# Projection y and second token layer by tiles of tokens, in products of 512 columns

**Profiler page.** How to read it: one execution, slowest core, us unless ns; L and a number is a source line. 1 busy time by engine, 2 the same in 40 slices (tenths; PEclk the granted TensorE clock), 3 DMA queues, 4 the chain that set the end, 5 groups by cost and what they waited for, 6 DMA issues and landing times.

```text
span 642.8 us, 12134 instructions
## 1 busy us (share of the span) xinstructions
PE 631.8 (98%) x4203; PEld 578.5 (90%) x4203; DVE 439.6 (68%) x1079; ACT 300.7 (47%) x738; POOL 141.6 (22%) x238
## 2 busy tenths in 40 slices
PE   8799999999999999999999999999999999999997
PEld 7689999889998999988999999888899889898886
DVE  5787898777876878767473656776757775755534
ACT  6866356443573344753356234453344453333421
POOL 4461327531134312353009400000000000000000
PEclk9999999999999999999999999999999999999999
DMA  8946344487344873446620364332452422522412
GB/s 218 236 75 141 84 120 124 122 182 143 91 124 132 177 138 90 113 134 168 153 68 2 112 159 139 102 128 66 134 170 90 154 76 67 163 66 67 163 34 99
DMA packets 190876, 77.53 MB, mean 121 GB/s; under 512 B 127328, under 2 KB 177056, under 8 KB 190816
## 3 DMA queue, kind: packets, MB, share of 16 engines
q1 hardware_dynamic: 190816, 76.76, 45.0%
HBM read 55.49 MB, written 21.23 MB: 119 GB/s over the span
## 4 chain that ended last, share of the span: by engine, by line
PE 94%; SPq 2%; DVE 1%; issue 1%; DMA 1%; ACT 0%; POOL 0%; DVEq 0%; ACTq 0%; POOLq 0%
PE ps L1344 69%; PE ps L1456 13%; PE ps L1394 5%; PE ps L1426 3%; SPq L515 2%; PE ps L1525 1%; PE ps L1404 1%; PE ps L1368 1%; PE ps L1444 1%; PE ps L1350 1%; PE ps L1471 0%; PE ps L1470 0%; DMA att<-in_q_dram 0%; DMA out_dram<-front 0%; DVE front L1243 0%
## 5 line engine op out<-in xcount | busy, mean ns | idle before, releaser
L1344 PE MATMUL ps<-arena 128*128 128x512 f32 (+2 forms) x2052 | 387.3, 341 | 0.0
L1344 PEld LDWEIGHTS ps<-arena 128*128 128x128 f32 x2052 | 329.5, 188 | 30.3
L1344 PE MATMUL ps<-att_r,arena 128*128 128x384 f32 x504 | 101.5, 336 | 0.0
L1344 PEld LDWEIGHTS ps<-att_r,arena 128*128 128x128 f32 x504 | 90.0, 188 | 7.0
L1456 PE MATMUL ps<-arena 128*128 128x288 f32 (+1 forms) x560 | 89.4, 316 | 0.0
L1456 PEld LDWEIGHTS ps<-arena 128*128 128x128 f32 x560 | 80.4, 188 | 4.1
L707 POOL TENSOR_SCALAR att<-att,rinv 128x128 f32<-128x128 f32 x144 | 53.8, 393 | 109.5 <-DVE rinv L1045 109.5
L806 ACT ACTIVATE att<-att,nmax 128x128 f32<-128x128 f32 x144 | 55.9, 390 | 27.5 <-DVE nmax L1034 27.2
L917 ACT ACTIVATE xT<-ps 128x384 f32<-128x384 f32 x54 | 26.5, 491 | 55.8 <-PE ps L1344 55.8
L1219 DVE TENSOR_TENSOR arena<-front,arena 128x1792 fp32r<-128x1792 f32 x16 | 32.4, 2025 | 19.6 <-ACT arena L909 19.5
L1034 DVE CUSTOM_DVE_ANT_0 att<-ps,mask 128x128 f32<-128x128 f32 x144 | 33.1, 286 | 12.1 <-PE ps L1394 7.9
(11 more groups left out here) (115 smaller groups left out, 690.6 us busy)
## 6 DMA issues: line engine op xcount, KB each, us to landing
front<-in_moe_w_ch_dram SPq DMA_DIRECT2D x18, 512.0 KB, 4.8
prob_blocks<-att SPq DMA_DIRECT2D x27, 256.0 KB, 2.3
att<-prob_blocks SPq DMA_DIRECT2D x108, 64.0 KB, 2.0
u_scratch<-uy SPq DMA_DIRECT2D x16, 288.0 KB, 2.7
front<-in_moe_w_ch_dram SPq DMA_DIRECT2D x18, 256.0 KB, 2.8
front<-in_moe_w_ch_dram SPq DMA_DIRECT2D x36, 128.0 KB, 3.2
early<-u_rows SPq DMA_DIRECT2D x18, 256.0 KB, 5.8
att<-in_v_dram SPq DMA_DIRECT2D x16, 256.0 KB, 3.4
```

The lines of the kernel that those rows point to most:

```text
L1344: ins = pe.matmul(dst, w[a], x[c], start=first and n == 0, stop=last and n == 2, skip_group_check=True)
```

**Timings so far.**

| | before |
|---|---|
| median of 3 runs | 641.67 us |
| the profiled execution's own time | 644.6 us |
| its span | 642.8 us |
| TensorE busy | 631.8 us, 98% |
| VectorE busy | 439.6 us, 68% |
| ScalarE busy | 300.7 us, 47% |
| GpSimd busy | 141.6 us, 22% |
| share of TensorE in the chain that ended last | 94% |
| TensorE's records | 4203 |
| mean granted TensorE clock | 0.996 |

**Task.**

```python
# q, k, v: (4, 8, 576, 64); d_model 512; w_in 512x1024; w_out 512x512; w_tok1 576x256; w_tok2 256x576; w_ch1 512x1536; w_ch2 1536x512
scores = where(0 <= query - key < 64, scale * q @ k.T, -1e9)
x = softmax(scores) @ v                       # (4, 576, 512), heads side by side
h = maximum(x @ w_in, 0.0)
u, v = h[..., :512], h[..., 512:]
v_n = (v - mean(v)) / sqrt(var(v) + 1e-06)
v_s = einsum('ts,bsd->btd', w_spatial, v_n) + b_spatial[None, :, None]
y = (u * v_s) @ w_out
h = maximum(y.transpose(0, 2, 1) @ w_tok1, 0.0) @ w_tok2
u2 = y + h.transpose(0, 2, 1)
out = u2 + maximum(u2 @ w_ch1, 0.0) @ w_ch2
```

**Patch.** y is computed by tiles of tokens: the gated values are the operand that is held, w_out streams, and a product has 512 columns. So y comes out with tokens on partitions, and the transposes of y are gone. The second token layer is turned in the same way. The tail of y (64 tokens) holds the high and the low part side by side in one 128-column operand, kept in xtail; the lower half of the result is copied by ScalarE and added by VectorE. y is kept in rows (y_rows), which are stored in rows as they are; VectorE's turn of 32x32 blocks now makes the copy for the channel layers. Attention times values uses two column tiles of 64 queries per pair of heads only where two such blocks stand next to each other in TensorE's list; elsewhere it is one matmul of 128 columns per pair of heads. The lists of passes of all engines are laid out anew. The core of the diff (the other lists, and semaphores that follow from these parts, are left out):

```diff
...
     LOOP_PE = (
-        "g00 S0 S1 + g10 + S2 S3 g20 + g30 + g01 + g11 + g21 + g31 + y00 S4 V0 V1 + y10 + y20 + y30 + y01 S5 V2 "
-        "t0 S6 + y11 + y21 + y31 + S7 t1 V3 t2 t3 t4 S8 V4 a0 a1 a2 v0 a3 a4 V5 V6 + v1 + b00 b10 b20 b30 b01 V7 "
-        "V8 b11 b21 b31 v2 + v3 + v4 + u00 + u10 + u20 + u30 + u01 + u11 + u21 + u31 +").split()
+        "S0 S1 g00 + g10 + S2 S3 g20 + g30 + g01 + g11 + g21 + g31 + y0 S4 V0 V1 + y1 + S5 y2 S6 V2 + y3 + S7 V3 "
+        "y4 + S8 V4 a0 a1 a2 a3 a4 v0 V5 V6 + v1 + b0 b1 b2 b3 V7 V8 b4 v2 + v3 + v4 + u00 + u10 + u20 + u30 + "
+        "u01 + u11 + u21 + u31 +").split()
     EPILOGUE_PE = (
-        "g00 + g10 + g20 + g30 + g01 + g11 + g21 + g31 + y00 + y10 + y20 + y30 + y01 + t0 t1 y11 + y21 + y31 + a0 "
...
+    COLUMN_TILES = {e[:3] for n, e in enumerate(PE_ORDER) if e[0] == "V" and "V" in (PE_ORDER[n - 1][0], PE_ORDER[n + 1][0])}
...
+        gate_row = gate[:, :, :].rearrange("p s n -> p (s n)")
+        y_rows = [uy[:, t * DM:(t + 1) * DM] for t in range(NT - 1)] + [gate_row[0:TAIL, 0:DM]]
+        turn_at = [early[:, START["t1"] - START["w_out"] + t * DM:START["t1"] - START["w_out"] + (t + 1) * DM] for t in range(NT - 1)]
+        turn_at.append(gate_row[TAIL:P, 0:DM])
+        assert (NT - 1) * DM <= SIZES["t1"] and (NT - 1) * DM <= KD * S and DM <= 2 * HALF
 
...
+        def u_tiles(x):
+
+            m, h = halved(x)
+            first = m * S + h * HALF
+            return [t for t in range(NT - 1) if t * DM < first + HALF and first < (t + 1) * DM]
...
-                if kind == "st":
-                    for h in range(2):
-                        sp.wait_ge(*unit_free(("b", b, 10 * x + h)))
-                    sp.dma_start(u2_dram[:, x, b * S:(b + 1) * S], uy3[:, x, :]).then_inc(u2_stored[x], 16)
+                if kind == "sr":
+                    sp.wait_ge(*unit_free(("b", b, x)))
+                    sp.dma_start(rows_dram[b * S + x * P:b * S + x * P + rows(x), :], y_rows[x]).then_inc(rows_stored[x], 16)
...
-                if kind == "sr":
-                    sp.wait_ge(u2_turned, KD * b + x + 1)
-                    for i in range(4):
-                        sp.dma_start(rows_dram[b * S:(b + 1) * S, x * P + 32 * i:x * P + 32 * i + 32].rearrange("(j p) n -> p j n", p=32),
-                                     turn_at[x][32 * i:32 * i + 32, :].rearrange("p (j n) -> p j n", n=32)).then_inc(rows_stored[x], 16)
+                if kind == "st":
+                    sp.wait_ge(u2_turned, U2_TURNED["ut", b, x])
+                    for i in range(rows(x) // 32):
+                        at = b * S + x * P + 32 * i
+                        sp.dma_start(u2_dram[:, at:at + 32].rearrange("(j c) n -> c j n", c=32),
+                                     turn_at[x][32 * i:32 * i + 32, :].rearrange("c (j n) -> c j n", n=32)).then_inc(u2_stored[x], 16)
...
             def relu_u(b, x):
                 m, h = halved(x)
                 if b > 0:
-                    act.wait_ge(u2_stored[m], 16 * b)
-                    act.wait_ge(u2_turned, KD * (b - 1) + m + 1)
+                    for t in u_tiles(x):
+                        act.wait_ge(rows_stored[t], 16 * b)
+                        apart(act)
+                        act.wait_ge(u2_turned, U2_TURNED["ut", b - 1, t])
+                        apart(act)
                 act.wait_ge(*unit_full(("u", b, x)))
                 act.activation(uy3[:, m, both[h]], ps[:, BANK_OF["u", b, x], 0:HALF], ACT.Relu).then_inc(acc_act, 1)
 
...
                 d, h = halved(x)
                 act.wait_ge(gate_f, GATE["sm", b, x])
-                act.activation(xhl[:, 0, d, both[h]], gate[:, (GATE["sm", b, x] - 1) % 2, :], ACT.Copy).then_inc(gate_hi, 1)
-
-            def y_out(b, x):
-                m, h = halved(x)
-                act.wait_ge(*unit_full(("y", b, x)))
-                act.activation(uy3[:, m, both[h]], ps[:, BANK_OF["y", b, x], 0:HALF], ACT.Copy).then_inc(acc_act, 1)
-
...
+            def y_out(b, t):
+                act.wait_ge(gate_f, max(GATE["sm", b, 10 * m + h] for m in range(KD) for h in range(2) if t in u_tiles(10 * m + h)))
+                act.wait_ge(*unit_full(("y", b, t)))
+                act.activation(y_rows[t], ps[:, BANK_OF["y", b, t], :], ACT.Copy)
+
+            def y_tail_out(b):
+
+                act.wait_ge(*unit_full(("y", b, NT - 1)))
+                act.activation(vtail, ps[TAIL:P, BANK_OF["y", b, NT - 1], :], ACT.Copy).then_inc(y_tail, 1)
+
+            def y_high(b, t):
+                if t == NT - 1:
+                    act.wait_ge(*unit_free(("y", b, t)))
+                    act.activation(vn[0:TAIL, 0, t, :], y_rows[t], ACT.Copy).then_inc(yt_hi, 1)
+                    return
+                act.wait_ge(*unit_full(("y", b, t)))
+                act.activation(vn[:, 0, t, :], ps[:, BANK_OF["y", b, t], :], ACT.Copy).then_inc(yt_hi, 1)
 
...
                 if b > 0 and x == 0:
-                    dve.wait_ge(rows_stored[KD - 1], 64 * b)
+                    dve.wait_ge(rows_stored[NT - 1], 16 * b)
+                    apart(dve)
+                    dve.wait_ge(*stored(NT - 1, b))
+                    apart(dve)
                 dve.wait_ge(*unit_full(("g", b, x)))
...
-            def yt_low(b, t):
-                r = rows(t)
+                src = gate[:, (n - 1) % 2, :]
+                if h == 1:
+                    dve.tensor_tensor(xtail[:, d, 1, :], src[:, HALF - TAIL:HALF], xtail[:, d, 0, :].bitcast(F32), ALU.subtract)
+                dve.tensor_tensor(xhl[:, 1, d, both[h]], src, xhl[:, 0, d, both[h]].bitcast(F32), ALU.subtract).then_inc(gate_lo, 1)
+
+            def y_tail_sum(b):
+                dve.wait_ge(y_tail, b + 1)
+                dve.tensor_tensor(y_rows[NT - 1], ps[0:TAIL, BANK_OF["y", b, NT - 1], :], vtail, ALU.add).then_inc(acc_dve, 1)
+
+            def y_low(b, t):
                 dve.wait_ge(yt_hi, YT_HI["th", b, t])
-                dve.tensor_tensor(vn_low(t), ps[0:r, BANK_OF["t", b, t], :], vn[0:r, 0, t, :].bitcast(F32), ALU.subtract) \
-                    .then_inc(acc_dve, 1)
+                src = y_rows[t] if t == NT - 1 else ps[:, BANK_OF["y", b, t], :]
+                dve.tensor_tensor(vn_low(t), src, vn[0:rows(t), 0, t, :].bitcast(F32), ALU.subtract).then_inc(acc_dve, 1)
 
...
-            def residual(b, x):
-                m, h = halved(x)
-                dve.wait_ge(*unit_full(("b", b, x)))
-                dve.tensor_tensor(uy3[:, m, both[h]], ps[:, BANK_OF["b", b, x], 0:HALF], uy3[:, m, both[h]], ALU.add) \
-                    .then_inc(acc_dve, 1)
-
-            def turn_residual(b, m):
-
-                if b > 0:
-                    dve.wait_ge(rows_stored[m], 64 * b)
-                dve.wait_ge(acc_dve, ACC_DVE["te", b, 10 * m + 1])
-                dve.transpose(turn_at[m], uy3[:, m, :]).then_inc(u2_turned, 1)
+            def residual(b, t):
+                dve.wait_ge(*unit_full(("b", b, t)))
+                dve.tensor_tensor(y_rows[t], ps[0:rows(t), BANK_OF["b", b, t], :], y_rows[t], ALU.add).then_inc(acc_dve, 1)
+
+            def turn_residual(b, t):
+
+                dve.wait_ge(*unit_free(("b", b, t)))
+                if t < NT - 1:
+                    apart(dve)
+                    dve.wait_ge(*unit_full(("b", b, NT - 1)))
+                dve.transpose(turn_at[t], y_rows[t]).then_inc(u2_turned, 1)
 
...
-                    keys = pT[:, g % 2, :].rearrange("k (p h q) -> k p h q", p=PAIRS, h=2)
+                    keys = pT[:, g % 2, :].rearrange("k (p n) -> k p n", p=PAIRS)
                 else:
                     pe.wait_ge(prob_back[g % 2], 64 * back_count(g))
-                    keys = pT[:, g % 2, :].rearrange("k (h i p r) -> k p h i r", h=2, i=2, p=PAIRS)
+                    keys = pT[:, g % 2, :].rearrange("k (i p r) -> k p i r", i=4, p=PAIRS)
                 for p in range(PAIRS):
-                    for h in range(2):
-                        c = slice(P * p + h * D, P * p + (h + 1) * D)
-                        ins = pe.matmul(tp[h * D:(h + 1) * D, bank, c], window[:, c], keys[:, p, h], start=True, stop=True)
+                    if ("V", b, blk) in COLUMN_TILES:
+                        for h in range(2):
+                            c = slice(P * p + h * D, P * p + (h + 1) * D)
+                            queries = keys[:, p, h * D:(h + 1) * D] if b == 0 else keys[:, p, 2 * h:2 * h + 2]
+                            ins = pe.matmul(tp[h * D:(h + 1) * D, bank, c], window[:, c], queries, start=True, stop=True)
+                        continue
+                    ins = pe.matmul(tp[:, bank, P * p:P * (p + 1)], window[:, P * p:P * (p + 1)],
+                                    keys[:, p], start=True, stop=True)
                 ins.then_inc(tp_full, 1)
...
-            def project(b, x, part):
-                m, h = halved(x)
-                acc = take_acc(("y", b, x)) if part == 0 else ps[:, BANK_OF["y", b, x], :]
+            def project(b, t, part):
```

(149 more changed lines are left out.)

26 lines of the change are left out of this document (13 added, 13 removed), and 28 rows, old and new, of tables (ALL_SP, FIRST_DVE, LOOP_DVE).

**Outcome.** Faster: a run takes 0.6% less time than it did.

The changed kernel takes 639.72 us (median of 6 runs, 638.3 to 639.89) beside 643.25 us of the kernel before (6 runs). The ratio is 0.994, with a 95% interval of 0.9924 to 0.9955. In a later comparison it took 639.02 us beside 643.87 us: ratio 0.9932 (0.9908 to 0.9955). So it is faster by 0.6 to 0.7%, 3.5 to 4.9 us.

A forecast was written before the change was run, and what follows sets the result against it. TensorE, busy for 98% of the span, was taken to bound the kernel. The sum was 641.7 - 5.2 (products) + 1.6 (lone value blocks) - 0.4 (new pairs) + 0.5 (waits), about 638; predicted 638.0 us, range 635.2 to 641.8.

The forecast's parts named there:

- the products: In y and the second token layer, 512-column products replace 288-column ones and y's transposes: net 1.3 us less per batch, 5.2 in four.
- lone value blocks: In attention times values, 18 of 36 blocks stand alone, each perhaps 0.1 us dearer: plus 1.4 to 1.8 us.
- new pairs: In the first batch, two newly paired value blocks give back about 0.4 us.
- The waits: An allowance of 0.5 us for new waits; the tail of y has four dependent steps, behind four parts of 1.4 us.
- fewer and wider: Drains on ScalarE and VectorE, fewer and wider, were put off TensorE's path, with no time of their own in the sum.
- The strongest way to the other side: Each batch's u stage overwrites tiles still to be stored and turned; waiting 1.5 us per batch would give about 643 us.

**Why the prediction was right, and where it was wrong.**

The kernel got faster by 3.5 to 4.9 us for two causes. About 3 us come from the products of 512 columns, after what new waits took of it: with only the new value rule (column tiles for adjacent value blocks, whole tiles for lone ones) the kernel took 641.91 us, with the whole change 639.02 us. The other 1 to 2 us come from the value rule, whose whole tiles take a stall of 2.5 us and a low clock out of the prologue (the work ahead of the first g product): with that rule alone 641.91 us in place of 643.87.

The prediction was 638.0 us in a range of 635.2 to 641.8, from 641.7 us less 5.2 for the products, plus 1.6 for lone value blocks in whole tiles, less 0.4 for new pairs, plus 0.5 for waits (the terms add up to 638.2). The direction and the range held, and the products are the larger part of the gain, as it said. That the forecast gain of 3.7 us lies so near the measured one is luck: three terms were off in ways that cancel.

**The products: right in kind, too small.** The forecast was 1.3 us per batch (1.9 less for y, 0.6 more for the second token layer). In the one middle batch in which TensorE did not wait, the stage took 80.83 us, against 82.54 us with the value rule alone: 1.7 us. The last stretch gave 1.8. So about 6.8 us were there to be had in four batches, by this estimate. Both terms were a little off. In the third batch y took 15.1 us of TensorE's slots with the value rule alone (96 products in 12.94 us, 20 transposes in 2.19) and 13.0 us changed, 2.1 less; the second token layer, with the other products around it, took 16.29 and 16.70 us, 0.4 more.

**The value blocks: the wrong sign.** Of 36 value blocks, 18 stand alone in the new order and go from column tiles to whole tiles. The step that failed was to charge them "perhaps 0.1 us" each, 1.4 to 1.8 us more, and nothing else. The price itself is right: with the value rule alone, a middle batch with three lone blocks took 0.36 us more (82.54 against 82.18). But the kernel before with only that rule was faster, 641.91 against 643.87 us (ratio 0.9977, 0.9961 to 0.9993), and 642.03 against 643.13 in another comparison. The cause lies at 27 us, in the prologue: with column tiles TensorE stood for 2.5 us in the middle of the transposes of w_spatial, and then ran at a granted clock of 0.50 for some microseconds; with whole tiles it did not. The changed kernel with column tiles put back everywhere stood for 3.1 us at the same transposes (2.1 of them for the transfer of w_spatial, 1.0 in the middle of the group, as before) and had the low clock again, and at 641.57 us (ratio 0.9987, up to 1.0009) no clear gain over the kernel before. The low clock came in 19 of 36 executions of the kernel before, and in none of 44 with the new rule; the other 17 of before had medians of 641.9 and 642.2 us, no slower than with the rule alone. The profile of before showed it: the longest of TensorE's waits was one of 2.5 us put down to "issue" (a wait for nothing that the profile shows), and the mean granted clock was 0.996. I read a total of 7 us of waits as small and asked of none whether the change would touch it.

**The waits: 0.5 us allowed, about 4 measured.** With the value rule alone the kernel took 641.91 us, with the whole change 639.02 us on the same chip: 2.9 us of the 6.8 that the products offer, which leaves 3.9. TensorE's waits between the first g product and the third u stage add up to 3.5 and 4.3 us in two profiles of the changed kernel, all or nearly all in the first two batches; the kernel before has one of 0.8 us there. The loss of the first batch is mostly VectorE's: it was busy 38.2 of 40 us there, and with five casts moved to ScalarE the kernel took 637.66 us in place of 639.02, and the stage 69.95 in place of 71.30. In the second batch part of it is the tail's store, on which the gate buffer waits; with that store issued first the stage took 82.48 us in place of 83.13 to 83.88, though the whole kernel (638.48 us, 4 runs) was not clearly faster by it. What keeps the rest stays open. The step that failed was to put the drains of ScalarE and VectorE off TensorE's path ("fewer and wider"): VectorE's busy time rose from 439.6 to 450.2 us, and from 80 to 120 us, where it was busy for 34.3 of 40 us before, it had 1.8 us left.

**The strongest way to the other side** was that the u stage of each batch would wait 1.5 us for tiles still to be stored and turned. No wait of a u stage came. Waits of that size came in two batches and at other places: VectorE, the tail's store and the transfers of the probabilities.

What remains open is why whole tiles, half the matmuls per lone block, remove the stall. In both profiles with column tiles TensorE stopped behind the same instruction (the 205th matmul record of each, the third of four transposes, with no semaphore between them), for 2.5 and 1.0 us, and the queues show two transfers of instructions between 27 and 29 us. With the value rule alone, two such transfers fall in the same two microseconds, in the other order, and there is no stall; but TensorE is then elsewhere in its program (175 matmul records by 28 us). The Trainium skill's page "Runtime: NRT & Kernel Launch" (section "Instruction fetch mechanics") says that a sequencer fetches its instructions by a DMA queue of its own, in blocks, and that this is mostly hidden. A fetch that comes late while the queues are full (the DMA share was 1.15 from 26 to 28 us in the profile of before) would give such a stall, and a stop behind the same instruction in two profiles agrees with it; but the share was 1.09 where no stall came, and no run here shows the cause.

**What to carry to other kernels.**

Before costing a change, ask of each wait and each low-clock slice on the page of before whether the change alters the instructions around it, in number or form; in the profile of before one stall of 2.5 us and the slow stretch behind it were worth 3.3 us, as much as two batches of the intended gain. Hold the profiled execution's own time beside the median (here 644.6 and 641.67 us): it can show a stall that only some executions have. When the bounding engine gets faster, look for stretches in which the next engine has little time left (here VectorE from 80 to 120 us, busy for 34.3 of 40 us before and 38.2 after), because the gain ends there, and count the copies added at the edges (tails, buffers that now hold two things). The stage table, same marks in each profile, tells where a gain is; the ratio of the whole kernel doesn't.

**What the runs showed of the hardware.**

Leaving column tiles costs TensorE 0.15 to 0.2 us: four transposes behind a lone block took 0.59 us in place of 0.44 in the kernel before, and behind one in whole tiles nothing was lost. The Trainium skill, "TensorEngine Tiling (Array Packing)", section "Key Properties", says that a change of the tiling mode drains TensorE; the trace agrees, with those numbers.

Two copies on VectorE took 3.3 and 3.7 times as long beside GpSimd's TENSOR_TENSOR. In the changed kernel (timelines of VectorE, then of GpSimd):

```profile
110.67 1.40 DVE L1036 COPY att<-att 64x512 f32<-64x512 f32 x1
112.09 1.56 DVE L1038 COPY att<-att 64x512 f32<-64x512 f32 x1
```

```profile
110.19 1.61 POOL L750 TENSOR_TENSOR arena<-xT,arena 128x512 fp32r<-128x512 f32 x1
111.76 1.61 POOL L756 TENSOR_TENSOR arena<-early,arena 128x576 fp32r<-128x576 f32 x1
```

The same copies take 0.42 us in the median of 12 each; here each ends 0.27 to 0.28 us behind GpSimd's instruction. The Trainium skill, "SBUF — State Buffer", section "Who interferes with whom", says that VectorE's copies and casts can need a pair of ports shared with GpSimd, and that the one that comes second is blocked until the first has finished. The trace agrees with it in these ends. The two copies lose 2.1 us of VectorE in the very stretch in which it bounds the kernel.

In the two profiles in which TensorE stood for 2.5 and 3.1 us at 27 to 31 us, the granted clock then was 0.50, the level of 1.2 GHz: in the kernel before from 32 to 34 us, and with column tiles everywhere from 30 to 36 us. The profiles without such a stall have 1.00 there.
